# A fused attention and channel-mixing kernel: mixing steps of the first batch one slot later on three engines, a wider use of a second buffer, and another order of the lead-in

## What was changed

Five things are done together.

- Batch 0's natural and low steps, which TensorE does in slots 46 to 50, are done by VectorE, ScalarE and GpSimd one slot later (LAGGED = 50), after that slot's row maximum or exponentials; their plan over the slots is a little denser.
- The second buffer for the turned P serves up to head 11 instead of head 9; it lies in the columns of batch 1 of the tensors for u, and its fifth chunk reaches into res, so the first load of res waits for head 11.
- U and V of the mixing go to the buffers of the hidden activations; they are loaded at slot 5 instead of slot 0, and rounded and split on GpSimd at slot 28 instead of on ScalarE at slot 5 and VectorE at slot 6.
- The lead-in has another order: VectorE makes the two products of Q or K in one instruction and K's rest before Q's products; SyncE waits for head 0's stacked operands before it issues head 1's, pair 1's K and V; V of pair 0 is split on ScalarE at slot 4 instead of 1.
- In the rounds that GpSimd rounds by itself it makes the rest right behind the rounding.

```diff
--- before.py
+++ after.py
@@ -33,17 +33,17 @@
 
 
 EARLY = 46
-MERGED, MLP_FROM = 46, 56
-PT_TWO = 9
+MERGED, LAGGED, MLP_FROM = 46, 50, 56
+PT_TWO = 11
 PV_ALONE = {3: 0, 4: 1}
 PV_SWITCH = {2: 0, 3: 1}
 PV_MERGED = {0: 0, 2: 1}
 
 MIX_ALONE = {6: [("natural", 0), ("natural", 1)],
-             7: [("natural", 2)],
-             8: [("natural", 3), ("low", 0), ("low", 1)],
-             9: [("natural", 4), ("low", 2)],
-             10: [("low", 3), ("low", 4)],
+             7: [("natural", 2), ("natural", 3)],
+             8: [("natural", 4), ("low", 0), ("low", 1)],
+             9: [("low", 2), ("low", 3)],
+             10: [("low", 4)],
              11: [("hidden", 0)],
              12: [("residual", 0)],
              13: [("residual", 1), ("turned_u", 0)],
@@ -62,7 +62,8 @@
 HEADS_STACKED = 3
 STACKED = 64
 ROPE_Q, ROPE_K = 0, 1
-FIRST_V = 1
+FIRST_V = 4
+LOW_RANK = 28
 SPLIT_Q, SPLIT_K, SPLIT_V = 1, 3, 6
 
 
@@ -255,16 +256,19 @@
         hs = sb("hs", [P, DM], F32R)
         us = sb("us", [P, NT, P], F32R)
         vs = sb("vs", [P, S], F32R)
-        uth, utl = sb("uth", [P, DB, UT], F32R), sb("utl", [P, DB, UT], F32R)
+        ubu, ub = sb_over("ub", "ubu", [P, DB * UT + TT * DM])
+        utl = sb("utl", [P, DB, UT], F32R)
+        uth = ub[:, 0:DB * UT].rearrange("p (c n) -> p c n", c=DB)
+        res = ubu[:, DB * UT:]
         w1h, w2h = sb("w1h", [P, WBUF, DM], F32R), sb("w2h", [P, WBUF, DM], F32R)
         w1u, w1l = sb_over("w1l", "w1u", [P, WBUF, DM])
         w2u, w2l = sb_over("w2l", "w2u", [P, WBUF, DM])
-        hth, htl = sb("hth", [P, 2, TB], F32R), sb("htl", [P, 2, TB], F32R)
-        res = sb("res", [P, TT * DM])
-        pt_buffers = ((pth, ptl), (uth[:, :, :].rearrange("p c n -> p (c n)")[:, 0:NT * S].rearrange("p (t n) -> p t n", t=NT),
-                                   utl[:, :, :].rearrange("p c n -> p (c n)")[:, 0:(NT - 1) * S].rearrange("p (t n) -> p t n", t=NT - 1)))
-        uraw = res[:, 0:NT * P].rearrange("p (t n) -> p t n", t=NT)
-        vmraw = res[:, NT * P:NT * P + S]
+        hu, hth = sb_over("hth", "hu", [P, 2, TB])
+        lu, htl = sb_over("htl", "lu", [P, 2, TB])
+
+        pt_buffers = ((pth, ptl), (ub[:, 0:NT * UT].rearrange("p (c n) -> p c n", c=NT)[:, :, S:2 * S], utl[:, :, S:2 * S]))
+        uraw = hu[:, :, :].rearrange("p x n -> p (x n)")[:, 0:NT * P].rearrange("p (t n) -> p t n", t=NT)
+        vmraw = lu[:, :, :].rearrange("p x n -> p (x n)")[:, 0:S]
 
         k_tables, q_tables, ident_loaded = sem("k_tables"), sem("q_tables"), sem("ident_loaded")
         first_loaded, mix_loaded, mix_consts = sem("first_loaded"), sem("mix_loaded"), sem("mix_consts")
@@ -421,7 +425,7 @@
 
             def load_res(p):
                 if p == 0:
-                    sp.wait_ge(mix_consts, 4)
+                    sp.wait_ge(pv_done, 2 * (PT_TWO + 1))
                 else:
                     sp.wait_ge(stored, 16 * TT * p)
                 assert stores[0] >= UT_NEEDED[p]
@@ -453,9 +457,11 @@
             sp.wait_ge(lo_split[1], 1)
             stack_k(sp, 0, 0)
             sp.wait_ge(lo_split[0], 1)
+            sp.wait_ge(stacked[0], STACKED)
+            stack_q(sp, 0, 1)
             sp.dma_start(raw[:, 1, :, 1], qk[1][:, :, 1]).then_inc(first_loaded, 16)
+            stack_k(sp, 0, 1)
             load_v(0)
-            stack_k(sp, 0, 1)
             load_v(1)
             for n in range(SLOTS):
                 r, s = divmod(n, 2 * NT)
@@ -463,12 +469,13 @@
                     load_v(r + 1)
                 if s == STACK and r + 1 < NPAIRS:
                     stack_pair(r + 1)
+                if n == STACK:
+                    sp.dma_start(uraw, u4).then_inc(mix_loaded, 16)
+                    sp.dma_start(vmraw, v4).then_inc(mix_loaded, 16)
                 if s == LOAD and r + 3 < NPAIRS:
                     load(r + 3)
                 if n == 0:
                     load(2)
-                    sp.dma_start(uraw, u4).then_inc(mix_loaded, 16)
-                    sp.dma_start(vmraw, v4).then_inc(mix_loaded, 16)
                 for b, what, t in mixes_of(n - STORE_LAG):
                     if what == "residual":
                         store_u(b, t)
@@ -501,6 +508,7 @@
                 if r in POOL_ROUNDS:
                     pool.wait_ge(roped[which], r + 1)
                     nc.gpsimd.tensor_copy(both[:, 1].bitcast(F32R), both[:, 0]).then_inc(qk_hi[which], 1)
+                    split_lo(r, which)
 
             def split_lo(r, which):
                 x, xs = raw[:, r % 2, 0, which], raw[:, r % 2, 1, which]
@@ -523,11 +531,11 @@
                     if r == 1:
                         pool.wait_ge(first_loaded, 32)
                     rope(r, 1)
-                if s == SPLIT_Q + 1:
+                if s == SPLIT_Q + 1 and r not in POOL_ROUNDS:
                     split_lo(r, 0)
                 if s == SPLIT_V + 1:
                     split_v(r)
-                if s == SPLIT_K + 1:
+                if s == SPLIT_K + 1 and r not in POOL_ROUNDS:
                     split_lo(r, 1)
 
             def split_x(b, t):
@@ -535,6 +543,19 @@
                 pool.wait_ge(x_hi, k + 1)
                 nc.gpsimd.tensor_tensor(xl[0:WT[t], k % XBUF], xn[0:WT[t], t], xh[0:WT[t], k % XBUF],
                                         ALU.subtract).then_inc(x_lo, 1)
+
+            def split_low_rank():
+                third, second = slice(3 * R, P), slice(R, 2 * R)
+                pool.wait_ge(mix_loaded, 32)
+                nc.gpsimd.tensor_copy(us[:, :, :], uraw).then_inc(mix_consts, 1)
+                nc.gpsimd.tensor_copy(vs[:, :], vmraw).then_inc(mix_consts, 1)
+                pool.wait_ge(mix_consts, 2)
+                nc.gpsimd.tensor_tensor(us[:, :, third], uraw[:, :, third], us[:, :, third],
+                                        ALU.subtract).then_inc(mix_consts, 1)
+                pool.wait_ge(mix_consts, 3)
+                nc.gpsimd.tensor_tensor(vs[second, :], vmraw[second, :], vs[second, :],
+                                        ALU.subtract).then_inc(mix_consts, 1)
+                pool.wait_ge(mix_consts, 4)
 
             def w1_rest(i):
                 pool.wait_ge(w1_hi, i + 1)
@@ -565,14 +586,16 @@
                 r, s = divmod(n, 2 * NT)
                 if r + 1 < NPAIRS and (r or s > ROPE_K):
                     prepare(r + 1, s)
-                if n <= MERGED:
+                if n <= LAGGED:
                     for b, what, t in mixes_of(n - 1):
                         if what == "natural":
                             split_x(b, t)
+                if n == LOW_RANK:
+                    split_low_rank()
                 if n == PRIME:
                     for i in range(2):
                         w1_rest(i)
-                if n >= MERGED:
+                if n >= LAGGED:
                     for of, *x in sequence(n):
                         if of == "mlp":
                             mlp(*x)
@@ -601,8 +624,7 @@
             split_qk(0, 1)
             split_qk(0, 0)
             act.wait_ge(lo_split[0], 1)
-            for j in range(2):
-                stack_q(act, 0, j)
+            stack_q(act, 0, 0)
             act.wait_ge(zeroed, 2)
 
             def exponentials(n):
@@ -688,6 +710,9 @@
                         round_p(*unit)
                     if n < NTILES:
                         exponentials(n)
+                    if MERGED < n <= LAGGED:
+                        for item in mixes_of(n - 1):
+                            mix(*item)
                     units = units[1:]
                 for unit in units:
                     round_p(*unit)
@@ -703,14 +728,10 @@
                         split_v(r + 1)
                 if n == FIRST_V:
                     split_v(0)
-                if n == NT:
-                    act.wait_ge(mix_loaded, 32)
-                    nc.scalar.activation(us[:, :, :], uraw, ACT.Copy).then_inc(mix_consts, 1)
-                    nc.scalar.activation(vs[:, :], vmraw, ACT.Copy).then_inc(mix_consts, 1)
                 if n == PRIME:
                     for i in range(2):
                         round_w1(i)
-                if n >= MERGED:
+                if n >= LAGGED:
                     for of, *x in sequence(n):
                         if of == "mlp":
                             mlp(*x)
@@ -722,13 +743,12 @@
         @block.vector
         def _(dve):
             def first_products(which):
-                x, xs = raw[:, 0, 0, which], raw[:, 0, 1, which]
-                nc.vector.tensor_tensor(x, x, cos_t[:, which], ALU.mult).then_inc(first_rope, 1)
-                nc.vector.tensor_tensor(xs, xs, sin_t[:, which], ALU.mult).then_inc(first_rope, 1)
+                both = raw[:, 0, :, which]
+                nc.vector.tensor_tensor(both, both, tables[:, :, which], ALU.mult).then_inc(first_rope, 1)
 
             def first_sum(which):
                 x, xs = raw[:, 0, 0, which], raw[:, 0, 1, which]
-                dve.wait_ge(first_rope, 2 if which else 4)
```

(14 more changed lines are left out.)

## What the kernel has to compute

```python
q_rot, k_rot = (rotate(q), rotate(k))
scores = scale * np.matmul(q_rot, k_rot.transpose(0, 1, 3, 2))
scores = scores - np.max(scores, axis=-1, keepdims=True)
attn = np.exp(scores)
attn = attn / (np.sum(attn, axis=-1, keepdims=True) + 1e-09)
attn_out = np.matmul(attn, v)
...
x = attn_out.transpose(0, 2, 1, 3).reshape(B, S, H * D)
h = x.transpose(0, 2, 1) @ U @ V
u = x + h.transpose(0, 2, 1)
out = u + np.maximum(u @ w_ch1, 0.0) @ w_ch2
```

## Where the time went without the edit

| what | value |
|---|---|
| median of 3 runs | 774.08 us (773.22 to 776.78) |
| the profiled execution's own time | 771.76 us |
| its span in the profile | 770.0 us |
| TensorE matmuls busy | 707.1 us (92%) |
| VectorE / ScalarE / GpSimd busy | 404.4 / 438.8 / 461.2 us |

### One profiled run, no edit

How to read it: one execution, slowest core, us unless ns; L and a number is a source line. 1 busy time by engine, 2 the same in 40 slices (tenths; PEclk the granted TensorE clock), 3 DMA queues, 4 the chain that set the end, 5 groups by cost and what they waited for, 6 DMA issues and landing times.

```text
span 770.0 us, 12193 instructions
## 1 busy us (share of the span) xinstructions
PE 707.1 (92%) x4252; PEld 636.0 (83%) x4252; DVE 404.4 (53%) x664; ACT 438.8 (57%) x944; POOL 461.2 (60%) x334
## 2 busy tenths in 40 slices
PE   0699977799999999999999999999999799999998
PEld 0688865699998878989998988789998579989996
DVE  2699986655556776444454466665554651112111
ACT  1588865666766665565565565666665233333331
POOL 2958857475849664674864966639333135655653
PEclk9999999999999999999999999999999899999999
DMA  7957674727392628438266273473532044444342
GB/s 232 261 154 191 178 193 150 218 70 207 109 266 88 187 83 241 157 107 264 103 186 201 79 213 137 141 199 97 140 122 69 28 156 159 148 148 164 123 168 79
DMA packets 74700, 119.59 MB, mean 155 GB/s; under 512 B 27152, under 2 KB 27280, under 8 KB 72848
## 3 DMA queue, kind: packets, MB, share of 16 engines
q1 hardware_dynamic: 73600, 116.98, 50.4%
q10 hardware_dynamic: 1040, 1.84, 0.8%
HBM read 81.04 MB, written 9.44 MB: 118 GB/s over the span
## 4 chain that ended last, share of the span: by engine, by line
PE 68%; DVE 9%; ACT 8%; issue 5%; POOL 4%; DMA 4%; SPq 1%; ACTq 0%; POOLq 0%; DVEq 0%
PE ps L984 23%; PE ps L1000 22%; PE ps L894 7%; PE ps L908 7%; PE ps L928 5%; DVE negmax L755 3%; ACT prob L616 2%; POOL raw L499 1%; PE ps L921 1%; DMA stack<-raw 1%; DMA tables<-in_sin 1%; DVE pth L768 1%; DMA res<-in_v 1%; DVE utl L831 1%; PE ps L966 1%
## 5 line engine op out<-in xcount | busy, mean ns | idle before, releaser
L542 POOL TENSOR_TENSOR w1l<-w1u,w1h 128x512 fp32r<-128x512 f32 x96 | 123.9, 1292 | 238.7 <-ACT w1h L660 238.7
L894 PE MATMUL ps<-stack 128*128 128x288 f32 (+1 forms) x640 | 118.2, 307 | 37.8 <-DMA stack<-raw 20.8
L755 DVE TENSOR_REDUCE negmax<-ps 128x1 f32<-128x576 f32 (+1 forms) x160 | 120.2, 751 | 61.0 <-PE ps L894 58.2
L840 DVE SCALAR_TENSOR_TENSOR htl<-ps,hth 128x384 fp32r<-128x384 f32 x96 | 53.5, 557 | 187.1 <-ACT hth L671 187.0
L627 ACT ACTIVATE pth<-ps 128x512 fp32r<-128x512 f32 x162 | 91.1, 566 | 89.0 <-PE ps L928 87.2
L894 PEld LDWEIGHTS ps<-stack 128*128 128x128 f32 (+1 forms) x640 | 95.0, 181 | 51.7 <-issue 24.9
L616 ACT ACTIVATE prob<-ps,negmax 128x576 f32<-128x576 f32 (+1 forms) x160 | 117.8, 737 | 33.8 <-DVE negmax L755 33.4
L984 PE MATMUL ps<-uth,w1h 128*128 128x384 f32 x384 | 132.6, 345 | 2.2 <-DVE utl L831 2.2
L984 PE MATMUL ps<-uth,w1l 128*128 128x384 f32 x384 | 129.8, 338 | 0.0
L984 PE MATMUL ps<-utl,w1h 128*128 128x384 f32 x384 | 129.5, 337 | 0.0
L671 ACT ACTIVATE hth<-ps 128x384 fp32r<-128x384 f32 x96 | 47.1, 490 | 141.9 <-PE ps L984 141.9
(11 more groups left out here) (70 smaller groups left out, 1084.7 us busy)
## 6 DMA issues: line engine op xcount, KB each, us to landing
w1u<-in_w SPq DMA_DIRECT2D x96, 256.0 KB, 2.6
w2u<-in_w SPq DMA_DIRECT2D x96, 256.0 KB, 2.7
stack<-raw SPq DMA_DIRECT2D x64, 288.0 KB, 4.5
raw<-in_qk SPq DMA_DIRECT2D x14, 1152.0 KB, 5.3
stack<-raw SPq DMA_DIRECT2D x60, 144.0 KB, 3.9
v2u<-in_v SPq DMA_DIRECT2D x16, 320.0 KB, 4.0
res<-scratch_u SPq DMA_DIRECT2D x18, 256.0 KB, 3.6
out<-res SPq DMA_DIRECT2D x18, 256.0 KB, 2.4
```

What stands on the lines that cost most here:

```text
L542: nc.gpsimd.tensor_tensor(w1l[:, at], w1u[:, at], w1h[:, at], ALU.subtract).then_inc(w1_lo, 1)
L755: nc.vector.tensor_reduce(negmax[0:WT[t], t:t + 1], scores_of(n, WT[t]), AX.XY, ALU.max, negate=True).then_inc(maxed, 1)
L894: mm = nc.tensor.matmul(ps[0:WT[t], at + c * BANK:at + c * BANK + CH], stack[:, g % HEADS_STACKED, 0, P * t:P * t + WT[t]], stack[:, g % H ...
```

## A guess before measuring

TensorE was taken as the limit from about 150 us, with two earlier stages not limited by it. 774.1 less 4 (lead-in), 4 (mixing's start) and 1 (second buffer) gave 765 us, 80% range 759.5 to 771.

## On the chip

Faster: a run takes 0.91% less time than it did.

| | before | after |
|---|---|---|
| median | 775.59 us (773.22 to 776.78, 5 runs) | 766.65 us (765.65 to 770.26, 5 runs) |
| the profiled execution's own time | 771.76 us | 770.26 us |
| its span | 770.0 us | 768.5 us |

The medians differ by 8.9 us. The ratio of the times, with its 95% interval, is 0.9909 (0.9882 to 0.9936), which is 7.1 us of 775.59 (5.0 to 9.2): faster in any case, with the 8.9 us near the upper end. The two profiled executions differ by 1.5 us only: that of before is faster than all five runs of its median, that of after is the slowest of its five. So the traces are compared here stage by stage, and times by their medians and ratios.

What follows compares the result with a forecast made beforehand.

Steps and rivals of the forecast that it cites:

- 4 us in the lead-in: Lead-in: earlier start and no wait for U and V, less later operands, together save 4 us.
- That wait, 4.1 us, goes: Lead-in, slots 6 to 7: the wait while U and V held ScalarE and VectorE disappears, saving 4.1 us.
- I take 1.5 us off the start: Lead-in: raw and V loads no longer share DMA queues with head 0's stacking; first scores 1.5 us earlier.
- I give back 1.5 us: Lead-in: head 1's operands, V 0 and pair 1 queue behind head 0's and come later, costing 1.5 us.
- Of the 5.3 and 6.1 us idle I take back 4: Mixing's start, slots 47 to 50: a one-slot lag removes waits for the slot's own transposes, saving 4 us.
- The second buffer ... 1 us: Heads 10 and 11: a second buffer drops a wait for the product with V before it, saving 1 us.
- Whatever brings the slots forward should reach the end nearly whole: Whole kernel: time gained in slots before about 150 us, where TensorE becomes the limit, carries almost fully to the end.
- The strongest counter-case: Slots 5 and 10: late head 1 and pair 1 operands cancel the lead-in gain, scores still wait; 775 us, same 0.14.

## Afterwards

### Why the prediction was right, and where its sizes were off

The forecast was 765 us, from 774.1 by 4 us in the lead-in, 4 us at the start of the mixing and 1 us by the second buffer. Measured were 766.65 us, 8.9 us less than the 775.59 of before by the medians and 7.1 by the ratio. The direction, the range and the two main mechanisms were right; the three sizes were not: the lead-in gave 5.1 to 7.1 us, the lag 1.2 to 2.5, the buffer nothing that is seen. That their errors cancelled is luck.

The main cause is the wait for U and V of the mixing in the lead-in. Before, ScalarE rounded them at slot 5 and VectorE split them at slot 6, both in program order ahead of their work for the scores, and V landed only at 33.33 us. With U and V alone put back at that place the changed kernel takes 772.61 us instead of 766.65: 6.0 of the 8.9 us by the medians, 4.9 of the 7.1 by the ratios.

1. "That wait, 4.1 us, goes": right, and too small; this is the term that was mis-sized in the lead-in. The 4.1 us are the 5.83 us between the row maxima of slots 6 and 7 less 1.71, said to be the most that an earlier slot took. It is their mean; single slots of that profile took 0.96 to 2.14 us. The larger miss is that one profile, of a fast execution (771.76 us), was taken for the usual case. From slot 6 to slot 10 it took 10.64 us, only 2.6 more than the 8.05 of the kernel after. With U and V put back the same slots took 14.93 us, 6.9 more: V landed at 35.35 us, VectorE's subtractions came behind it, and slot 7 came 10.12 us after slot 6. With the whole lead-in put back (U and V, the order of loads and stacking, VectorE's products, GpSimd's rests) they took 13.46 us, 5.4 more: V landed at 36.23 us, and 2.4 us came from the clock, since slots 7 to 10 took 7.22 us instead of 4.81. TensorE had stood still for 3.84 us and ran at half its clock until about 44 us, and VectorE waited for its scores. Here the fallen clock cost time only where TensorE was on the path: with U and V alone put back it fell as well, behind 5.70 us without a matmul (0.50 from 36 to 40 us, scores of 1.33 us instead of 0.80), and slots 7 to 10 took 4.81 us even so. The Trainium skill, in "TensorE: Matmul & The Clock Gate", section "What's actually happening", says that the array's clock is throttled by default and that activity releases it; the half clock behind the 5.70 us without a matmul agrees. How often the kernel before lost time to its clock is not shown: its profile had 0.996 as the mean granted clock, 32 other runs of it 0.986 to 0.993 and 771.23 to 778.33 us.
2. "I take 1.5 us off the start" and "I give back 1.5 us": the first scores came 2.6 us earlier (18.19 against 20.81), and most of it was given back. With the old order of loads and stacking alone put back the kernel takes 766.89 us, so the order is worth 0.2 us by the medians, near the zero of these two terms. By the traces it is 1.2 us ahead at slot 40.
3. What the forecast had not: GpSimd took over the split of U and V at slot 28, 3.4 us of work. It came late with the next pair, and TensorE waited 1.43 us for head 8's operands at slot 40. With the split at slot 38 this wait is gone; the median stays (766.54 us).
4. "Of the 5.3 and 6.1 us idle I take back 4": the mechanism was right, the term too large. Without the lag the kernel takes 769.11 us, so the lag is worth 2.5 us by the medians and 1.2 by the ratios; the rows of slots 46 to 52 give 0.8 to 2.0 us (25.18 without it, 23.20 to 24.36 with it). ScalarE's idle time for VectorE's x, 1.35 and 1.11 us in the kernel without the lag, is what the lag takes away. The idle 3.2 us at slot 46, at the passage from two score buffers to one, lies before the lagged steps and stayed (3.19 us before, 3.20 after): it should not have been counted as theirs.
5. "The second buffer ... 1 us": nothing is seen. With the buffer used up to head 9 only the kernel takes 766.16 us, and slots 52 to 60 take 30.84 us either way. The step that failed: a wait in the program was priced with no row that shows ScalarE waiting there.
6. "Whatever brings the slots forward should reach the end nearly whole": in part. From slot 64 to slot 100 the lead of 3.9 us between the two profiles is kept, but at 360 us the profile of after lost 3.6 of it. In the times, the wait for U and V (6.0), the lag (2.5) and the order (0.2) make 8.7 of the 8.9 us by the medians, and 6.2 of the 7.1 by the ratios; neither sum is sharper than about 2 us, the half width of the intervals. The 1.2 us of the order and the 1.6 us of the later split, which the traces show at slot 40, are not seen in the medians.

The strongest counter-case, operands of head 1 and pair 1 so late that they eat the gain, came true for 0.87 us at slot 5 only.

### What to carry to other kernels

A load that an in-order engine awaits ahead of its main work costs the whole pipeline its absolute landing time, however early the rest starts: place the use of constants as late as their consumer allows, and ask which engine then has the slack. If such a wait leaves TensorE without work for some microseconds, ask whether the slots behind it wait for TensorE: the half clock cost 2.4 us where they did and nothing where they did not. Compare the profiled execution's own time and mean granted clock with those of other runs before taking one profile for the usual case. A wait in the program is worth something only if a row shows an engine standing in it.

### What the runs showed of the hardware

Stand-stills of nearly the same length had different ends: 3.19 us at slot 46 left the clock at 1.00 in the profile of before, 3.20 us at the same slot took it to 0.50 in the profile of after, and 3.20 us did the same in the kernels without the lag, with the buffer up to head 9 and with the old order of loads.

VectorE's subtraction for U, 128 x 160 with two SBUF inputs, took 0.33 us in the kernel before and 1.25 us with U and V put back into the changed kernel, where it ended at 37.94 us, just after a 2.62 us product of GpSimd that had run from 35.13 to 37.75 us. The subtraction for V, 32 x 576, behind it took 1.85, 1.88 and 1.10 us in three kernels (before, U and V put back, whole lead-in put back). In all three it started while a GpSimd instruction ran, and ended 0.61 us after the end of that one (36.88 and 36.27, 39.85 and 39.24, 39.02 and 38.41). The GpSimd instruction that overlapped its end was longer than usual each time: 1.08, 1.07 and 3.15 us, where the same lines take 0.66, 0.66 and 2.63 a few microseconds earlier or later. The pairs in this order, the second with the product ahead of it:

```profile
34.70 1.57 POOL L500 TENSOR_TENSOR raw<-raw 128x576 f32<-128x576 f32 x1
35.03 1.85 DVE L874 TENSOR_TENSOR vs<-res,vs 32x576 fp32r<-32x576 f32 x1
```

```profile
35.13 2.62 POOL L505 TENSOR_TENSOR raw<-raw,tables 128x1152 f32<-128x1152 f32 x1
...
37.83 1.41 POOL L506 TENSOR_TENSOR raw<-raw 128x576 f32<-128x576 f32 x1
37.97 1.88 DVE L899 TENSOR_TENSOR vs<-lu,vs 32x576 fp32r<-32x576 f32 x1
```

```profile
37.67 0.74 POOL L507 CAST raw<-raw 128x576 fp32r<-128x576 f32 x1
37.92 1.10 DVE L898 TENSOR_TENSOR vs<-lu,vs 32x576 fp32r<-32x576 f32 x1
```

The Trainium skill, in "SBUF — State Buffer", section "SBUF: two separate sides", says that such an operation and GpSimd exclude each other on a shared port pair for a whole instruction; these times agree, though no run here varied it on its own.

The third thing is not settled. In the profile of after the lead of 3.9 us shrank again at 360 us:

```profile
358.69 0.63 ACT L682 ACTIVATE w1h<-w1u 128x512 fp32r<-128x512 f32 x1 [3.23 <-DMA w1u<-in_w]
...
362.05 0.47 PE L1017 MATMUL ps<-w2h,hth 128*128 128x512 f32 x1 [1.97 <-DVE htl L860]
```

```profile
360.00:365.00 5.00, 3.03 (x9) 2.38 (x9) 1.25 (x2) 2.46 (x6) 4.41 (x4) 0.74 0.61 243
```

TensorE waited 2.0 us there for the hidden activations, behind ScalarE's rounding of w1, which waited 3.2 us for a load of w1; and the clock fell. TensorE's wait near this place was 2.7 us with the buffer used up to head 9, 1.9 with U and V put back, 1.6 with the split at slot 38 and 0.7 without the lag; there was none before, with the whole lead-in put back, or with the old order of loads and stacking alone put back. So the five profiles with the new order have it and the three with the old order do not, one profile of each. Whether the order is the cause, and which transfers collide there, was not tried; if it is, this is where the 1.2 us lead of the new order is lost again.
